# Warm-up products, shorter first states and three nearer jobs in a gated recurrence with two feed-forward layers

### What is the reference?

```python
def _attn_ref(q, k, v, alpha):            # each (4, 8, 768, 48)
    state = zeros((B, H, D, D))
    for t in range(S):
        state = alpha[:, :, t, :, None] * state + einsum('bhd,bhe->bhde', k[:, :, t], v[:, :, t])
        y[:, :, t] = einsum('bhd,bhde->bhe', q[:, :, t], state)
    return y
def _moe_ref(x, w_in, w_out):             # x (3072, 384), w_in (384, 2048), w_out (2048, 384)
    h = x @ w_in
    return maximum(0.01 * h, h) @ w_out
def _moe2_ref(x, w_in, w_out):
    h = x @ w_in
    return where(h > 0, h, exp(minimum(h, 0)) - 1) @ w_out
# reference: x = attn, heads joined to rows of 384; x = _moe_ref(x); return _moe2_ref(x)
```

### What does the change do?

- The decays of job 0 are loaded in two transfers, one from SyncE's queue and one from ScalarE's, where there was one.
- TensorE runs extra products (warm_up) into free banks between the steps of jobs 0 and 1.
- For jobs 0 and 1 ScalarE copies the first update into state_in (see_first), and the last addition of the carried state is put off until after make_low_y(0) (end_first_states). The picks of low parts of job 0 wait for it.
- VectorE scans the decays of job 2 after the copies of the picked low parts, and the rest of its preparation stands after make_low(0) and make_low(1). ScalarE casts the fourth weight tile after the picked high parts.
- Job 2 moves from slot 3 to slot 4, and all that hangs on its slot with it.
- Jobs 4, 5 and 6 are attended in the slot of the next job's scores, one slot later than before.

```diff
--- before.py
+++ after.py
@@ -27,7 +27,7 @@
 FIRST_LAYER = (1, 1, 2, 2, 2, 2, 2)
 SECOND_LAYER = (2, 2, 2, 2, 2, 2)
 SPACING = 4
-EARLY_SLOTS = (3, 8, 12, 16, 20, 24, 30, 34, 37, 40)
+EARLY_SLOTS = (4, 8, 12, 16, 20, 24, 30, 34, 37, 40)
 LONE_JOBS = 9
 
 
@@ -103,13 +103,15 @@
             else:
                 JOB_SLOT[d] = STEPS * (blk - 1) + SPACING * (i - 1) - 1
     FIRST_JOBS = 2 * FIRST_LAYER[0]
+
+    NEAR_JOBS = (4, 5, 6)
     SLOT_JOB = {slot: d for d, slot in JOB_SLOT.items()}
 
 
 
     ATTEND_AT = {}
     for d, slot in JOB_SLOT.items():
-        near = d >= LONE_JOBS - 1 and d + 1 in JOB_SLOT
+        near = (d >= LONE_JOBS - 1 or d in NEAR_JOBS) and d + 1 in JOB_SLOT
         ATTEND_AT[JOB_SLOT[d + 1] if near else slot + 3] = d
     ATTEND_SLOT = {d: slot for slot, d in ATTEND_AT.items()}
 
@@ -254,6 +256,7 @@
         turn_copied = sem("turn_copied")
         updates_ready = sem("updates_ready")
         state_steps = sem("state_steps")
+        first_seen = sem("first_seen")
         scores_ready = sem("scores_ready")
         scores_masked = sem("scores_masked")
         picks_made = sem("picks_made")
@@ -310,6 +313,14 @@
 
             return 16 * per * sum(loads(e) for e in range(d % NB, d + 1, NB))
 
+        def decay_count(d):
+
+            return load_count(d, 1) + (16 if d % NB == 0 else 0)
+
+        def first_decays(u):
+            to = decay_of(0).rearrange("p (u c) -> p u c", u=2)
+            return to[:, u, 0:2 * 2 * SEG], qkd[0, u, :, 2 * HTOK:2 * HTOK + 2 * 2 * SEG]
+
         def prepared_after(d):
 
             return 4 * (d + 1)
@@ -388,7 +399,10 @@
 
         def steps_after(d):
 
-            return sum((6, 6, 5)[place(e)[1]] for e in range(d + 1))
+
+            if d < FIRST_JOBS:
+                return 4 * (d + 1)
+            return sum((6, 6, 5)[place(e)[1]] for e in range(d + 1)) - FIRST_JOBS
 
         def moves(d):
 
@@ -430,6 +444,9 @@
 
                 wait(sp, y_ready, d - NB + 1)
                 for hf, c0, n, at in parts:
+                    if d == 0:
+                        sp.dma_start(*first_decays(0)).then_inc(decay_loaded[nb], 16)
+                        continue
                     src = qkd[ab, hf * PAIRS + u0:hf * PAIRS + u0 + 2].rearrange("u p c -> p u c")
                     to = decay_of(d).rearrange("p (u c) -> p u c", u=2)
                     sp.dma_start(to[:, :, at * 2 * SEG:(at + n) * 2 * SEG],
@@ -681,6 +698,13 @@
                         made = nc.scalar.copy(pick[rows, i, row:row + n], ident[rows, r0:r0 + n])
                 made.then_inc(picks_made, 1)
 
+            def see_first(d):
+
+                act.wait_ge(updates_ready, d + 1)
+
+                act.wait_ge(masks_ready, MASKS_MADE)
+                nc.scalar.copy(state_in[:, d % 2, 1, :, 0, 0:DH], updates_of(d, 0)[:, :, 0]).then_inc(first_seen, 1)
+
             def make_high_y(d):
                 act.wait_ge(y_ready, d + 1)
                 nc.scalar.copy(first_y(x_hi, d, 1), result_of(d, 1))
@@ -690,17 +714,20 @@
                 act.wait_ge(picked, PICK_ORDER.index(k) + 1)
                 nc.scalar.copy(x_hi[:, 0, k, 0:UT], picked_high(k)).then_inc(x_hi_ready, 1)
 
+            nc.scalar.dma_start(*first_decays(1)).then_inc(decay_loaded[0], 16)
             make_picks()
             copy_turned(0)
             cast_weights(0, 0)
+            see_first(0)
             copy_turned(1)
             cast_weights(1, 0)
+            see_first(1)
             cast_weights(2, 0)
             make_high_y(0)
-            cast_weights(3, 0)
             make_high_y(1)
             for k in PICK_ORDER:
                 cast_picked(k)
+            cast_weights(3, 0)
             for j in range(LAG):
                 start_g(j)
                 make_high(j)
@@ -733,7 +760,7 @@
             steps_done = 0
 
             def scan_decay(d):
-                dve.wait_ge(decay_loaded[d % NB], load_count(d, 1))
+                dve.wait_ge(decay_loaded[d % NB], decay_count(d))
 
                 wait(dve, prepared, prepared_after(d - 2))
                 nc.vector.tensor_tensor_scan(running[:, d % 2, :], decay_of(d), restart[:], 0.0, ALU.mult,
@@ -815,7 +842,11 @@
                 wait(dve, y_ready, d - 1)
                 if s == 0:
 
-                    stepped(nc.vector.tensor_copy(seen(0, 1), updates_of(d, 0)[:, :, 0]))
+                    if d < FIRST_JOBS:
+
+                        dve.wait_ge(first_seen, d + 1)
+                    else:
+                        stepped(nc.vector.tensor_copy(seen(0, 1), updates_of(d, 0)[:, :, 0]))
                     stepped(nc.vector.tensor_tensor(now, updates_of(d, 0)[:, :, 0], decayed(1), ALU.mult))
                     for u in range(2):
                         stepped(nc.vector.scalar_tensor_tensor(
@@ -826,9 +857,17 @@
                     stepped(nc.vector.tensor_tensor(now, seen(0, 1), updates_of(d, 1)[:, :, 0], ALU.add))
                     stepped(nc.vector.tensor_tensor(seen(1, 0), now, decayed(1), ALU.mult))
                 stepped(nc.vector.tensor_tensor(seen(1, 1), seen(1, 0), updates_of(d, 0)[:, :, 1], ALU.add))
-                if not last_unit(d):
+                if not last_unit(d) and d >= FIRST_JOBS:
                     stepped(nc.vector.tensor_tensor(now, seen(1, 1), updates_of(d, 1)[:, :, 1], ALU.add))
                 assert steps_done == steps_after(d)
+
+            def end_first_states():
+                nonlocal steps_done
+                for d in range(FIRST_JOBS):
+                    now = state[:, pairs_of(d):pairs_of(d) + 2, :]
+                    nc.vector.tensor_tensor(now, state_in[:, d % 2, 1, :, 1, 0:DH], updates_of(d, 1)[:, :, 1],
+                                            ALU.add).then_inc(state_steps, 1)
+                steps_done += FIRST_JOBS
 
             def split_x(blk, i, k):
                 layer, first, n = BLOCKS[blk]
@@ -905,16 +944,18 @@
             carry_state(1)
             mask_scores(1)
             make_low_y(0)
-            scan_decay(2)
+            end_first_states()
             make_low_y(1)
             for k in PICK_ORDER:
                 copy_picked(k)
+            scan_decay(2)
+            make_low(0)
             invert(2, LATER)
-            make_low(0)
+            chain_decays(2)
+            make_low(1)
             invert(2, EARLIER)
-            chain_decays(2)
             for slot in range(SLOTS):
-                if slot + 1 < SLOTS:
+                if 0 < slot < SLOTS - 1:
                     make_low(slot + 1)
                 if slot in STATES_AT:
                     carry_state(STATES_AT[slot])
@@ -1021,7 +1062,9 @@
 
                 pe.wait_ge(scores_masked, 2 * (d + 1))
 
-                pe.wait_ge(state_steps, steps_after(d) - (1 if d < FIRST_JOBS else 0))
+                pe.wait_ge(state_steps, steps_after(d))
+                if d < FIRST_JOBS:
+                    pe.wait_ge(first_seen, d + 1)
                 qt = q_of(d)
                 begun = set()
 
@@ -1129,18 +1172,28 @@
             turn_keys(0)
             score(0)
             update_states(0)
+            warm_up(2, o_ps[0])
             turn_keys(1)
+            warm_up(2, o_ps[0])
             update_states(1)
             score(1)
+
+            pe.wait_ge(scores_masked, 2)
+            warm_up(1, s_ps[0])
             attend(0)
+
+            warm_up(2)
             attend(1)
             pe.wait_ge(picks_made, 1)
 
             pe.wait_ge(y_copied, 1)
             pe.wait_ge(y_low_ready, 1)
-            for x, to, done in ((x_hi, picked_high, picked), (x_lo, picked_low, low_picked)):
-                pick_rows(0, 0, x, to, done)
-                pick_rows(0, 1, x, to, done)
+            pick_rows(0, 0, x_hi, picked_high, picked)
+            pick_rows(0, 1, x_hi, picked_high, picked)
+
+            pe.wait_ge(state_steps, steps_after(FIRST_JOBS - 1) + FIRST_JOBS)
+            pick_rows(0, 0, x_lo, picked_low, low_picked)
+            pick_rows(0, 1, x_lo, picked_low, low_picked)
             pe.wait_ge(y_copied, 2)
             pick_rows(1, 2, x_hi, picked_high, picked)
             pick_rows(1, 1, x_hi, picked_high, picked)
```

### What does the profiler show before the change?

The page is one execution under the profiler, slowest core; times in us unless marked ns, Lnnn a source line. Parts: engine busy times, 40 slices in busy tenths (PEclk is TensorE's granted clock), DMA queues, the critical chain, the costliest instruction groups (busy, mean ns, idle before and its releaser), DMA issues.

```text
span 880.5 us, 16785 instructions
## 1 busy us (share of the span) xinstructions
PE 871.6 (99%) x6822; PEld 731.6 (83%) x6822; DVE 494.4 (56%) x924; ACT 298.4 (34%) x571; POOL 71.5 (8%) x76
## 2 busy tenths in 40 slices
PE   7999999999999999999999999999999999999998
PEld 6999988888888888888888888888888888888886
DVE  8898786675665566632132655454454454444443
ACT  4543233223323322322444422333333332333322
POOL 8330000000000000000165300000000000000000
PEclk8999999999999999999999999999999999999999
DMA  8673423223312222200233200200200200200101
GB/s 244 194 215 90 97 65 84 67 54 93 89 53 87 50 52 58 88 10 10 79 102 90 89 1 1 72 1 0 73 1 1 71 1 1 73 1 0 37 1 36
DMA packets 50427, 53.46 MB, mean 61 GB/s; under 512 B 8880, under 2 KB 44080, under 8 KB 50352
## 3 DMA queue, kind: packets, MB, share of 16 engines
q1 hardware_dynamic: 47232, 39.39, 16.1%
q0 software_dynamic: 2560, 12.58, 4.7%
q10 hardware_dynamic: 560, 0.43, 0.2%
HBM read 38.62 MB, written 9.44 MB: 55 GB/s over the span
## 4 chain that ended last, share of the span: by engine, by line
PE 97%; DVE 2%; DMA 0%; ACT 0%; issue 0%; DVEq 0%
PE h_ps L1099 15%; PE o_ps L1114 15%; PE o_ps L1116 15%; PE o_ps L1115 15%; PE h_ps L1101 15%; PE h_ps L1100 15%; PE s_ps L1040 2%; PE s_ps L972 1%; PE s_ps L1066 1%; PE a_ps L983 1%; DVE q_k_decay L762 1%; PE s_ps L1012 0%; PE a_ps L1012 0%; PE h_ps L1012 0%; DMA q_k_decay<-qkd 0%; DVE w_lo L778 0%
## 5 line engine op out<-in xcount | busy, mean ns | idle before, releaser
L885 DVE TENSOR_TENSOR g_lo<-g,g_hi 128x512 fp32r<-128x512 f32 (+1 forms) x208 | 135.6, 652 | 232.9 <-ACT g_hi L648 98.4
L1099 PE MATMUL h_ps<-x_hi,w_hi 128*128 128x512 f32 (+1 forms) x624 | 236.4, 379 | 0.0
L1114 PE MATMUL o_ps<-g_hi,w_hi 128*128 128x512 f32 (+1 forms) x624 | 234.4, 376 | 0.0
L1116 PE MATMUL o_ps<-g_hi,w_lo 128*128 128x512 f32 (+1 forms) x624 | 232.8, 373 | 0.0
L1101 PE MATMUL h_ps<-x_hi,w_lo 128*128 128x512 f32 (+1 forms) x624 | 232.7, 373 | 0.0
L1100 PE MATMUL h_ps<-x_lo,w_hi 128*128 128x512 f32 (+1 forms) x624 | 232.7, 373 | 0.0
L1115 PE MATMUL o_ps<-g_lo,w_hi 128*128 128x512 f32 (+1 forms) x624 | 232.7, 373 | 0.0
L1114 PEld LDWEIGHTS o_ps<-g_hi,w_hi 128*128 128x128 f32 x624 | 117.5, 188 | 21.4
L1099 PEld LDWEIGHTS h_ps<-x_hi,w_hi 128*128 128x128 f32 x624 | 117.6, 188 | 21.1 <-DVE x_lo L850 0.2
L1101 PEld LDWEIGHTS h_ps<-x_hi,w_lo 128*128 128x128 f32 x624 | 117.6, 188 | 21.0
L1116 PEld LDWEIGHTS o_ps<-g_hi,w_lo 128*128 128x128 f32 x624 | 117.5, 188 | 21.0
(11 more groups left out here) (110 smaller groups left out, 462.8 us busy)
## 6 DMA issues: line engine op xcount, KB each, us to landing
w_raw<-w_layers POOLq DMA_DIRECT2D x32, 384.0 KB, 4.0
q_k_decay<-qkd SPq DMA_DIRECT2D x32, 224.0 KB, 4.1
x_raw<-x_mid SPq DMA_DIRECT2D x6, 768.0 KB, 5.7
x_mid<-y_out SPq DMA_DIRECT2D x5, 768.0 KB, 4.2
q_k_decay<-qkd SPq DMA_DIRECT2D x16, 227.5 KB, 3.1
q_k_decay<-qkd SPq DMA_DIRECT2D x32, 112.0 KB, 2.7
v_t<-v_pairs SPq DMA_DIRECT2D x16, 192.0 KB, 4.2
x_raw<-y_pair SPq DMA_DIRECT2D x64, 48.0 KB, 2.0
```

The lines of the kernel that those rows point to most:

```text
L885: nc.vector.tensor_tensor(g_lo[:, j % G_SLOTS, 0:n], g[:, s, 0:n], g_hi[:, j % G_SLOTS, 0:n].bitcast(F32), ALU.subtract).then_inc(g_lo_rea ...
L1099: mm(ps, w_hi[:, m, cols], x_hi[:, blk % 2, k, 0:n], start=(k == 0), stop=False)
L1114: mm(ps, w_hi[:, m, cols], g_hi[:, s, 0:n], start=(m == 0), stop=False)
L1116: last = mm(ps, w_lo[:, m, cols], g_hi[:, s, 0:n], start=False, stop=(m == STEPS - 1))
```

### How long did it take before?

| | |
|---|---|
| median of 3 runs | 882.63 us |
| profiled execution | 882.45 us, span 880.5 us |
| TensorE busy | 871.6 us (99%) |
| VectorE busy | 494.4 us (56%) |
| ScalarE busy | 298.4 us (34%) |
| GpSimd busy | 71.5 us (8%) |
| chain that ended last | PE 97%, DVE 2% |

### What was expected?

The prediction took TensorE, running products nearly without a gap from 24.02 us on, to bound the kernel; 882.6 us less 0.5 us for the opening and 0.9 us for near jobs gave 881.2 us, range 878.8 to 883.3 us.

### Faster or slower?

About level: a run takes 0.3% more time than it did.

The changed kernel took 885.04 us, the median of 20 runs (883.97 to 887.53 us), against 882.54 us (20 runs, 881.75 to 884.72 us) for the kernel before: a ratio of 1.003 with a 95% interval of 1.0023 to 1.0036. It is slower by 0.3%. One of the 12 executions of the kernel with both alterations, further down, was a slow one (1450.80 us at a mean clock of 0.557); it counts in that kernel's median of 882.22 us (882.16 us without it) and not in its ratio.

The account below looks back on a forecast made before the run.

Parts of the forecast that it names:

- The opening starts the first product 2 us earlier: Opening: job 1's attention and the picks shorten by roughly 2 us, first product near 22 us.
- The scan holds back the third low part: Opening: job 2's scan moves to about 23.7 us, third product near 25.5 us against 26.39 us, leaving 0.9 us.
- What is then lost ends at zero: Opening: job 2's scores near 35.3 us, seventh product near 36.5 us; early gain perhaps all spent, 0.5 us kept.
- the term for the eighth tile's load: Opening: the eighth weight tile's cast waits for its load until 32.17 us, with job 2's scaling behind its low part.
- The near jobs save 0.3 us each: Three near jobs: scores behind an attention take 0.48 against 0.62 us, one switch of product size goes; 0.9 us saved.
- The way named as the strongest to slower: Opening: eighth tile's delayed load still takes 7 us, job 2's scores near 37.6 us, TensorE waits 3 us, about 884.3 us.

Follow-up runs that it names:

- the kernel with both alterations: The changed kernel with job 6's split in slot 27 and GpSimd's third and fourth low weight parts freed of job 2's scan: 882.22 us, ratio 0.9995.

### Why was the prediction wrong?

The prediction was 881.2 us (878.8 to 883.3 us), no change most likely; measured were 885.04 us, slower by 0.3%.

**The main cause.** The changed kernel has two new waits, and together they are more than what it gains. It gains 2.4 us at the first product and 1.0 us at the three nearer jobs, and loses 3.6 and 1.2 us behind them. In the opening, GpSimd's third low weight part waits for the scan of job 2, which now stands behind the last x_lo copy: it ran at 23.66 us and not at 20.49 us, TensorE waited 1.32 us for it, and the fourth part and the loads of the seventh and eighth weight tile came later in turn. Job 2's scaling stands behind the eighth tile, and TensorE waited another 0.60 us for it. In slot 25, VectorE waits 2.8 us for the transfers of job 6's results, attended one slot later than before but split in the same slot, and job 7's attention waits 1.13 us for its state behind that. With the low parts freed of the scan alone the kernel took 883.70 us, with the split two slots later alone 883.66 us, with both 882.22 us (ratio to the kernel before 0.9995, interval 0.9985 to 1.0005), where it took 885.04 us with neither.

**Point by point.**

- *The opening starts the first product 2 us earlier, near 22 us.* Right in the profiled execution: 21.65 us against 24.02 us, at a granted clock of 1.00 (2.4 GHz) where it was 0.55. It isn't so in every one: with the same opening and only job 6's split moved, the first product started at 23.36 us. The share of the warm-ups in it wasn't shown: without them the kernel took as long (885.04 us), at a mean clock of 0.992 against 1.000.
- *The scan holds back the third low part, so the third product starts near 25.5 us.* Right: 25.52 us.
- *What is then lost ends at zero, with job 2's scores at 35.3 us and the seventh product at 36.5 us, where it stood.* This step failed, by the term for the eighth tile's load. The scores came at 36.61 us, the seventh product at 37.61 us, 1.2 us later than before. The sum kept the tile's cast at 32.17 us, where it had been; it began at 33.31 us, since the load could go out only behind the delayed fourth low part (28.50 us, before 25.32 us). From the cast on the sum was near: 3.30 us to the scores, where it had 3.1 us. The same 3.3 us from the cast to the scores, with TensorE waiting 0.60 to 0.78 us for them, stand in five of the seven variants of the changed kernel (in one of them, with job 2 in slot 3, from the seventh tile's cast). From the first product to job 3's scores it was 27.11 us where it had been 23.52 us. Of these 3.6 us, freeing the low parts from the scan gave back 1.7 us (25.43 us). With the scan in its old place the way was 26.00 us, and with the first inversion too in VectorE's wait for ScalarE 24.79 us; of that last 1.2 us at least half is the eighth tile's load, which landed faster in that execution, and not the order. With job 2 back in slot 3 it was 24.61 us, and the scores then hung on the seventh tile's load. What makes up the last 1.3 us stays open. VectorE's first g_lo took 1.83 us in the changed kernel instead of 0.42 us and a tiny operation on the decays 0.87 us instead of 0.1 us, both while GpSimd made a low part, but VectorE stood 0.65 us for the eighth tile's cast after them, so they didn't set the start of job 2's scores.
- *The near jobs save 0.3 us each, 0.9 us.* Right in size: 0.96 us in the changed kernel, 0.95 us on the kernel before alone (882.13 against 882.95 us).
- *What hangs on a near job's slot.* Missed, and the sum had no term for it: the results of the attended job have a reader at a fixed slot. Moving job 6's attention from slot 23 to 24 left one slot, some 2.2 us, for a copy, five transfers issued 0.6 us apart and 2.8 us to land. It cost 1.17 us, more than the three near jobs bring; with the split moved two slots later this way was back at 10.96 us. The cost differs between executions: job 7's attention waited 1.13 us here, 1.53 us with the low parts freed and 0.40 us without the warm-ups.
- *The way named as the strongest to slower*, job 2's scores held by the late load until 37.6 us and 884.3 us, was the right one in kind: they came at 36.6 us. Its sum doesn't come out of its own terms, though: the third low part 3.2 us later and an unchanged 7 us for the load give a cast at 35.4 us and scores at 38.4 us. They came sooner because the load took less, 5.1 us from the end of the fourth low part to the cast. It had 0.10 as its chance, which was too little for a load that had already been waited for.

The Trainium skill, on its page "SBUF — State Buffer", section "SBUF: two separate sides", says that a VectorE operation with two SBUF inputs and a GpSimd operation that reads SBUF take a shared pair of ports in turn, and that the later one stands until the other is done. This trace agrees: g_lo at 23.93 us ended 0.3 us after GpSimd's part (25.47 us), and the inversions beside GpSimd's work, which read one tensor, kept their 1.77 us.

**What stays open.** The two profiled executions differ by 1.4 us at the last copies, the medians by 2.5 us. One execution of each was traced, and the changed kernel's was among its faster ones (884.21 us), so where the other 1.1 us arise isn't shown. A candidate is the opening: its first product came 1.7 us later in the other execution of the same opening, in which the clock had fallen, and of the changed kernel's 20 executions the five with a mean clock of 0.998 or less took 886.60 to 887.53 us, the others 883.97 to 886.35 us.

### What carries over to other kernels?

Time won ahead of a steady stretch is kept only if every producer of that stretch comes forward too: look up which scan, load or low part each of the next products waits for, and what that waits for in turn. When an operation is moved by a slot, list the readers of its result and what lies between (copy, transfers, split), and move the ones with a fixed slot along. On an engine that runs in order, the places where it waits for another are worth filling with what has to be done anyway. And when a stretch gets shorter from one run to the next, look whether a transfer in it took as long as before: of 1.2 us here that looked like the gain of a better order, at least half stood in a load that landed faster.

### What did the runs show of the hardware that I had not expected?

- VectorE's operations on two tensors are stretched by GpSimd's: g_lo 0.42 us alone, 1.39 to 1.83 us beside a low part of GpSimd, and an operation on 112x2 values 0.87 us. Reciprocals beside the same work took 1.77 us as ever. GpSimd's own fourth part took 2.50 and 2.48 us in the two runs in which it met the scan of job 2 on VectorE, and 1.80 to 1.86 us otherwise.
- The end of the kernel isn't constant: from the last output copies to the end of the span it was 4.0 to 4.2 us in seven of the ten traces, 5.4 us in one and 6.1 us in two. Differences of 1 us between medians of 11 runs may come from there, which isn't shown.
- The same load of 384 KB doesn't take the same time. From its issue to the cast that waited for it, the eighth weight tile took 6.85 us before, 4.81 us in the changed kernel, 6.14 us with the low parts freed. An earlier issue was partly spent on a longer load.
- The share of the clock alone tells little of the time: without the warm-ups the median run had a mean clock of 0.992, which is an estimate of 14 us at half clock (0.008 x 883 / 0.5), and its median time was that of the kernel with a clock of 1.000.
